# Another order of loads and operand parts around the eight attention pairs of an attention and MLP kernel

**Profiler page.** How to read it: one execution, slowest core, us unless ns; L and a number is a source line. 1 busy time by engine, 2 the same in 40 slices (tenths; PEclk the granted TensorE clock), 3 DMA queues, 4 the chain that set the end, 5 groups by cost and what they waited for, 6 DMA issues and landing times.

```text
span 731.9 us, 15824 instructions
## 1 busy us (share of the span) xinstructions
PE 696.6 (95%) x6328; PEld 615.8 (84%) x6328; DVE 414.6 (57%) x644; ACT 361.8 (49%) x634; POOL 352.1 (48%) x278
## 2 busy tenths in 40 slices
PE   4699999999999969999999999999999999999998
PEld 2466767667777759999999999999999999988886
DVE  7797887978889893442438337243232454845100
ACT  2666765766767717335363245634535446605100
POOL 4468757648678795445565000543554453410000
PEclk9679999999999999999999999999999999999999
DMA  9925774666735501000100000110011001301001
GB/s 235 235 69 136 169 171 123 171 155 157 162 111 124 117 24 59 30 30 29 57 29 1 1 0 1 33 55 30 29 30 56 29 29 43 129 1 73 29 30 43
DMA packets 30445, 55.50 MB, mean 76 GB/s; under 512 B 4656, under 2 KB 18096, under 8 KB 30384
## 3 DMA queue, kind: packets, MB, share of 16 engines
q1 hardware_dynamic: 30000, 54.20, 28.1%
q10 hardware_dynamic: 384, 0.46, 0.3%
HBM read 48.30 MB, written 3.19 MB: 70 GB/s over the span
## 4 chain that ended last, share of the span: by engine, by line
PE 85%; DVE 6%; issue 2%; POOL 1%; ACT 1%; DMA 1%; SPq 0%; DVEq 0%; POOLq 0%
PE pair_bank L1440 14%; PE pair_bank L1441 14%; PE pair_bank L1442 14%; PE pair_bank L1330 8%; PE hot_bank L1350 7%; PE hot_bank L1440 5%; PE hot_bank L1441 4%; PE hot_bank L1442 4%; DVE turned_p L1040 2%; PE bank L1395 2%; PE bank L1350 2%; PE bank L1441 2%; PE bank L1440 2%; PE bank L1442 2%; PE bank L1397 1%
## 5 line engine op out<-in xcount | busy, mean ns | idle before, releaser
L1189 DVE TENSOR_TENSOR u<-hot_bank,u 128x384 f32<-128x384 f32 x80 | 44.4, 556 | 137.0 <-ACT u L697 127.9
L697 ACT ACTIVATE u<-pair_bank 128x384 f32<-128x384 f32 x120 | 58.7, 491 | 121.9 <-PE pair_bank L1442 121.8
L739 ACT ACTIVATE prob<-pair_bank,least,matched 128x768 f32<-128x768 f32 x96 | 95.3, 993 | 46.6 <-DVE least L1014 39.0
L1330 PE MATMUL pair_bank<-mk,sq 128*128 128x386 f32 x384 | 94.8, 372 | 12.1 <-ACT prob L739 6.0
L1014 DVE TENSOR_REDUCE least<-pair_bank 128x1 f32<-128x770 f32 x96 | 91.0, 948 | 21.5 <-PE pair_bank L1330 20.8
L1040 DVE STREAM_TRANSPOSE turned_p<-prob 128x768 f32<-128x768 f32 x96 | 92.8, 967 | 11.7 <-PE bank L1350 11.3
L1330 PEld LDWEIGHTS pair_bank<-mk,sq 128*128 128x128 f32 x384 | 69.2, 200 | 35.3 <-issue 16.9
L1440 PE MATMUL pair_bank<-y_hi,g_hi 128*128 128x384 f32 x240 | 80.8, 337 | 0.0
L562 POOL TENSOR_TENSOR g_sum<-g_raw,g_raw 128x256 f32<-128x256 f32 x20 | 18.1, 907 | 111.5 <-PE hot_bank L1442 111.5
L575 POOL TENSOR_TENSOR g_raw_lo<-g_raw,g_hi 128x768 fp32r<-128x768 f32 x20 | 38.2, 1910 | 64.7 <-ACT g_hi L697 64.7
L1350 PE MATMUL hot_bank<-turned_p,v_rep 32*64 32x192 f32 x1152 | 57.7, 328 | 2.5 <-issue 1.7
(11 more groups left out here) (184 smaller groups left out, 1831.5 us busy)
## 6 DMA issues: line engine op xcount, KB each, us to landing
qk_raw<-in_qk SPq DMA_DIRECT2D x31, 384.0 KB, 6.9
v_rep<-in_v SPq DMA_DIRECT2D x48, 192.0 KB, 4.6
w_raw<-in_w SPq DMA_DIRECT2D x16, 256.0 KB, 3.8
sq<-sq SPq DMA_DIRECT2D x16, 192.0 KB, 3.3
inverse_all<-inverse_rows SPq DMA_DIRECT2D x16, 192.0 KB, 3.4
wo_raw<-in_wo SPq DMA_DIRECT2D x12, 256.0 KB, 3.4
out<-out_sb SPq DMA_DIRECT2D x12, 256.0 KB, 2.0
wo_raw<-in_wo SPq DMA_DIRECT2D x4, 512.0 KB, 8.7
```

Of the source, the lines that this page charges most:

```text
L697: return act.activation(dst, src, ACT.Copy)
L739: act.activation(chunks(prob[k % 2][:, :]), scored[:, :, 0:HALF], ACT.Exp, bias=least[:, k:k + 1], scale=matched[:, k:k + 1], accum_out=ro ...
L1189: dve.tensor_tensor(acc, src, acc, ALU.add).then_inc(done, 1)
L1330: mm = pe.matmul(pair_bank[k % 2][:, kc, 0:HALF + MARKS], sq[hd][:, part, q0:q0 + 128], mk[hd][:, part, kc, :], start=(part == 0), stop=(p ...
```

**Timings so far.**

| | before |
|---|---|
| span, profiled execution | 731.9 us (its own time 733.77 us) |
| TensorE busy | 696.6 us, 95% |
| VectorE busy | 414.6 us, 57% |
| ScalarE busy | 361.8 us, 49% |
| GpSimd busy | 352.1 us, 48% |
| chain that ended last | PE 85%, DVE 6%, issue 2%, POOL 1%, ACT 1%, DMA 1% |
| 0 to 30 us | PE busy 16.27, PE clock 0.92, DMA engines 0.97 busy |
| 249 to 266 us | PE busy 15.05, DVE 16.41, POOL 17.00, ACT 7.27 |
| 262 to 272 us | PE busy 4.86, DVE 9.97, POOL 10.00, ACT 0.98 |
| GpSimd before B11's low parts (245.85 us) | idle 4.21 us, for ACT's high part |
| TensorE before T3's first product (271.21 us) | idle 4.29 us, released by DVE's attention output (L1046), the first of which starts at 270.46 us |
| T3's products on the chain, 271.87 to 272.83 us | 0.32 us each; those of B11 at 252 us start 0.17 to 0.18 us apart |

**Reference program.**

```python
# q, k, v: 2 x 8 heads x 768 x 64; 6 hash bits per row; f32 throughout
q_bits = (q @ proj > 0); k_bits = (k @ proj > 0)
mask = bucket(q_bits)[:, None] == bucket(k_bits)[None, :]
scores = where(mask, q @ k.T / sqrt(64), -1e9)
attn = softmax(scores) @ v                     # per head
x = attn.transpose(0, 2, 1, 3).reshape(1536, 512)
h = ((x @ w1) * (x @ w2)) @ w3 @ w_out         # w1, w2: 512 x 1024; w_out: 1024 x 512
out = (sigmoid(h @ w_gate) * (h @ w_val)) @ w_out2
```

**Patch.**

- Loads: the projection goes ahead of half of head 0's raw data on ScalarE's queue; raw data of heads 2 and 3 go ahead of most of the weights.
- Heads 0 and 1: the doubled copy of q is made by ScalarE (a second activation) instead of a DMA; head 0's k parts are made by GpSimd instead of VectorE; a small copy on ScalarE stands ahead of head 0's q. Bits and code of head 2 come one step later.
- TensorE's filler transposes: 22, 10 and 14 (a new one, behind head 0's one-hot rows) instead of 10 and 14.
- Behind the last pair: T3's low parts go from VectorE to GpSimd, B22's high parts from GpSimd to ScalarE, and VectorE scales the attention outputs ahead of T1's low parts instead of behind them.

```diff
@@ -56,7 +56,7 @@
 
 SCALE = 1.0 / float(np.sqrt(D))
 PEN = float(2 ** 60)
-WARM = (10, 14)
+WARM = (22, 10, 14)
 
 
 
@@ -71,7 +71,7 @@
 SUM_AT = {T1: 1, T3: 2, T2: 3, T4: 4}
 LOW_ORDER = (B11, T3, T1, B22, T2, B21, T4)
 X_HI_ORDER = ((T2, 0), (T2, 1), (T1, 0), (T1, 1), (B21, 0), (B21, 1), (T4, 0), (T4, 1))
-X_LOW_ORDER = ((T3, 0), (T3, 1), (T2, 0), (T2, 1), (T1, 0), (T1, 1), (B21, 0), (B21, 1), (T4, 0), (T4, 1))
+X_LOW_ORDER = ((T2, 0), (T2, 1), (T1, 0), (T1, 1), (B21, 0), (B21, 1), (T4, 0), (T4, 1))
 PAIRS1, PAIRS3 = KF // 2, KF2 // 2
 
 
@@ -108,6 +108,7 @@
         shift = at("shift", [128, 1], F32, CONST + 1408)
         zeros = at("zeros", [128, 1, 1], F32, CONST + 1440)
         least = at("least", [128, STEPS], F32, CONST + 1024)
+        scratch = at("scratch", [128, 1], F32, CONST + 1152)
         matched = at("matched", [128, STEPS], F32, CONST + 1088)
         hot = at("hot", [128, 2, D], F32R, XLO + 35 * KB)
         q_scale = at("q_scale", [128, 1], F32, XLO + 35 * KB + 512)
@@ -238,7 +239,7 @@
         def sem(name):
             return ctx.enter_context(nc.semaphore(name))
 
-        first_parts, first_marked = sem("first_parts"), sem("first_marked")
+        first_parts, first_k, first_marked = sem("first_parts"), sem("first_k"), sem("first_marked")
         zeroed, consts_ready, proj_loaded = sem("zeroed"), sem("consts_ready"), sem("proj_loaded")
         shift_loaded, scales_set, hot_set = sem("shift_loaded"), sem("scales_set"), sem("hot_set")
         pattern_set, marks_zeroed = sem("pattern_set"), sem("marks_zeroed")
@@ -268,7 +269,7 @@
         x_sum4_begun, x_t2_taken = sem("x_sum4_begun"), sem("x_t2_taken")
         x_hi_early, x_low_early = sem("x_hi_early"), sem("x_low_early")
         x_hi_done, x_ready = sem("x_hi_done"), sem("x_ready")
-        x_t3_done, x_b11_done = sem("x_t3_done"), sem("x_b11_done")
+        x_t3_done, x_b11_done, x_t3_low = sem("x_t3_done"), sem("x_b11_done"), sem("x_t3_low")
         h_hi_done, h_ready = sem("h_hi_done"), sem("h_ready")
         wp_hi_done, wp_ready = sem("wp_hi_done"), sem("wp_ready")
         x2_mm, x2_kept, sums_done = sem("x2_mm"), sem("x2_kept"), sem("sums_done")
@@ -349,7 +350,8 @@
                 eng.wait_ge(q_lo_done, n)
                 eng.wait_ge(k_lo_done, n)
             else:
-                eng.wait_ge(first_parts, 3)
+                eng.wait_ge(first_parts, 1)
+                eng.wait_ge(first_k, 2)
 
         def mark(eng, n, done):
 
@@ -368,6 +370,8 @@
                 if n > 2:
                     split_done(sp, n - 3)
                     sp.wait_ge(bits_done, n - 2)
+                if n in (3, 4):
+                    sp.wait_ge(doubled[n - 3], 16)
                 head = slice(D * (n % 2), D * (n % 2) + D)
                 for rows in (UP, DOWN):
                     sp.dma_start(raw(n)[rows, :, :], qk_d[n // 2, head, :, :]).then_inc(raw_loaded[n % 3], 16)
@@ -411,8 +415,8 @@
 
             def pair(p):
 
-                double_q(2 * p + 1)
                 if p > 0:
+                    double_q(2 * p + 1)
                     write_rows(p)
                     spread_rows(p)
                 if p + 2 < PAIRS:
@@ -440,16 +444,15 @@
 
             sp.dma_start(raw(0)[UP, :, :], qk_d[0, UP, :, :]).then_inc(raw_loaded[0], 16)
             load_raw(1)
+            load_raw(2)
             load_wo1(0)
             load_w3(0, 0)
-            double_q(0)
-            load_raw(2)
             load_wo1(1)
-            load_w3(0, 1)
+            load_raw(3)
             load_wo1(2)
             load_wo1(3)
+            load_w3(0, 1)
             load_v(0)
-            load_raw(3)
             for p in range(PAIRS - 1):
                 pair(p)
             double_q(HEADS - 1)
@@ -630,6 +633,11 @@
                 pool.wait_ge(x_sums_done, 2)
                 pool.wait_ge(x_done, 2 * (PAIRS - 2))
                 x_sum(T2, T3, B11, ALU.add)
+                for side in range(2):
+                    pool.wait_ge(x_t3_done, side + 1)
+                    pool.wait_ge(x_sums_done, side + 3)
+                    pool.tensor_tensor(x_low(T3, side), x_raw(T3, side), x_high(T3, side).bitcast(F32),
+                                       ALU.subtract).then_inc(x_t3_low, 1)
                 pool.wait_ge(hot_mm, 2 * HEADS)
                 pair_raw_low(0, 0)
                 for side in range(2):
@@ -641,8 +649,6 @@
                 pool.wait_ge(s_done, STEPS * PAIRS)
                 pool.wait_ge(x_sums_done, 4)
                 x_sum(T1, B22, T2, ALU.subtract)
-                for side in range(2):
-                    rounded(x_high(B22, side), x_raw(B22, side)).then_inc(x_hi_early, 1)
                 for side in range(2):
                     pool.wait_ge(x_hi_early, side + 1)
                     pool.wait_ge(x_sums_done, side + 5)
@@ -663,6 +669,13 @@
                 pool.memset(mk[hd][:, 0, :, HALF:HALF + MARKS].bitcast(F32), 0.0).then_inc(marks_zeroed, 1)
                 pool.memset(mk[hd][UP, 1, :, HALF:HALF + MARKS].bitcast(F32), 0.0).then_inc(marks_zeroed, 1)
             pool.wait_ge(marks_zeroed, 4)
+            landed(pool, 0)
+            pool.tensor_tensor(k_part(0, ALL, 0), chunks(raw(0)[:, 1, :]),
+                               k_scale[:, :].rearrange("p (a b) -> p a b", a=1).broadcast_to([128, KC, HALF]),
+                               ALU.mult).then_inc(first_k, 1)
+            pool.wait_ge(first_k, 1)
+            pool.tensor_tensor(k_part(0, UP, 1), chunks(raw(0)[UP, 1, :]), k_part(0, UP, 0).bitcast(F32),
+                               ALU.subtract).then_inc(first_k, 1)
             for p in range(PAIRS - 1):
                 pair(p)
             last_pair()
@@ -788,6 +801,8 @@
                         keep_x(p - 1, 3)
                     if first and k == 2:
                         hot_q_rows(1)
+                        act.wait_ge(q_hi_odd, 1)
+                        act.activation(q_part(1, UP, 1), raw(1)[UP, 0, :], ACT.Copy, scale=SCALE).then_inc(doubled[1], 16)
                     if first and k == 3:
                         hot_k_rows(1)
                     if not last and k == 4:
@@ -817,12 +832,14 @@
                         pair_raw_high(1, 1)
 
 
+            act.dma_start(pr[:, :, :], proj_d[:, :, :]).then_inc(proj_loaded, 16)
             act.dma_start(raw(0)[DOWN, :, :], qk_d[0, UP, :, :]).then_inc(raw_loaded[0], 16)
-            act.dma_start(pr[:, :, :], proj_d[:, :, :]).then_inc(proj_loaded, 16)
             for hf in range(2):
                 act.dma_start(shift[64 * hf:64 * hf + 64, :], shift_d[:, :]).then_inc(shift_loaded, 16)
             act.wait_ge(scales_set, 4)
+            copy(scratch[:, :], q_scale[:, :])
             q_high(0)
+            act.activation(q_part(0, UP, 1), raw(0)[UP, 0, :], ACT.Copy, scale=SCALE).then_inc(doubled[0], 16)
             hot_q_rows(0)
             hot_k_rows(0)
             exp(0, 0)
@@ -886,6 +903,8 @@
             x_operand_high(T1, 0)
             kept1(0, 0, 1, u_x)
             x_operand_high(T1, 1)
+            for side in range(2):
+                copy(x_high(B22, side), x_raw(B22, side)).then_inc(x_hi_early, 1)
             kept2(0, 0, 0, u_x)
             kept2(0, 0, 1, u_x)
             kept4(0, 0, 0, u_x)
@@ -1049,11 +1068,7 @@
 
             def x_operand_low(q, side):
 
-                if q == T3:
-                    dve.wait_ge(x_t3_done, side + 1)
-                    dve.wait_ge(x_sums_done, 3 + side)
-                else:
-                    dve.wait_ge(x_hi_done, X_HI_ORDER.index((q, side)) + 1)
+                dve.wait_ge(x_hi_done, X_HI_ORDER.index((q, side)) + 1)
                 if q == T2:
                     dve.wait_ge(x_sums_done, 5 + side)
                     dve.wait_ge(x_sum4_begun, 1)
@@ -1105,7 +1120,7 @@
                         code(1)
                     if first and k == 3:
                         mark(dve, 1, first_marked)
-                    if first and k == 4:
+                    if first and k == 5:
                         code(2)
                     if k == 8 and not last:
                         code(2 * p + 3)
@@ -1152,15 +1167,9 @@
                     dve.wait_ge(pattern_set, n)
             dve.wait_ge(hot_set, 2)
             dve.tensor_copy(hot[:, :, :], summed[:, :, :]).then_inc(hot_set, 1)
-            dve.wait_ge(scales_set, 4)
-            landed(dve, 0)
-            dve.tensor_scalar(k_part(0, ALL, 0), chunks(raw(0)[:, 1, :]), k_scale[:, :], None,
-                              ALU.mult).then_inc(first_parts, 1)
             dve.wait_ge(shift_loaded, 32)
             code(0)
-            dve.wait_ge(first_parts, 1)
-            dve.tensor_tensor(k_part(0, UP, 1), chunks(raw(0)[UP, 1, :]), k_part(0, UP, 0).bitcast(F32),
-                              ALU.subtract).then_inc(first_parts, 1)
+            landed(dve, 0)
             dve.wait_ge(q_hi_even, 1)
             dve.tensor_tensor(q_part(0, DOWN, 0), raw(0)[DOWN, 0, :], q_part(0, DOWN, 0).bitcast(F32),
```

(11 more changed lines are left out.)

**After the run.** Change in run time: -1.6%.

The kernel went from 733.5 to 722.8 us (medians of four runs each; 721.86 to 723.71 after), a ratio of 0.9837 with a 95% interval of 0.981 to 0.9865. The profiled executions have spans of 731.9 and 719.9 us, 12.0 us apart.

What follows compares the result with a forecast made beforehand. TensorE was taken as the chain from the two moved stretches on, so their savings come off the end: 733.2 - 3.2 (lead-in) - 7.5 (tail) = 722.5 us, with 718.5 to 726.5 for eight in ten.

Steps and rivals of the forecast that it cites:

- the term put highest: Behind the last pair: attention's outputs scaled from 262 us instead of 270.46, T3 starting near 263.7 instead of 271.21; 7.5 us.
- The tail: From the last pair to the MLP's first products: 7.5 us earlier T3, about 1.5 more from faster products, about 1.5 given back; 7.5 us.
- The full clock: T3's first products, at 0.32 us each (half B11's rate), would no longer be slow after so short a gap; about 1.5 us gained.
- The later low parts of T1: Behind the last pair: T1's low parts, now behind the outputs and slowed by GpSimd, give back about 1.5 us.
- The front: Lead-in to the first pair: first scores start at 15.0 to 15.5 us instead of 18.57; counted as 3.2 us.
- the projection's place: At the start: with the projection issued first, bits start near 7.5 us instead of waiting until it lands at 10.49.
- The copy of q for head 1: First pair: ScalarE's copy removes a DMA wait at 33.51 us, but the marks end only 0.7 us earlier; worth 0 by itself.
- The other side: Delayed exponentials and kept products, crowded-out weights and later T1 sums make T2 and T3 wait: about 734.5 us; slower given 0.02.

**Why the prediction was right, and where two of its terms were not.**

The time was forecast at 722.5 us, within 718.5 to 726.5, and was 722.8 us. The main cause of the gain, and the term put highest, is that attention's last outputs no longer wait in VectorE's list, so the two banks that T3's products need are free when TensorE comes to them. Before, TensorE idled 4.29 us ahead of T3; after, not at all, and the stretch from the last pair's end to the output of B22's products fell from 29.33 to 22.00 us. With only the edits behind the last pair the kernel took 728.4 us against 735.05, and that stretch 21.65 us. It is not one edit that does it. With the outputs put back behind T1's low parts the kernel took 722.8 us, with T3's low parts put back on VectorE 722.0 us, and with both put back 727.9 us, with the idling at 3.20 us again. Either edit clears VectorE's list in time, with B22's high parts on ScalarE in each of these runs. Moving those alone (both others put back) took the stretch from 29.33 to 28.24 us.

- **The tail, forecast 7.5 us, measured 7.33 by the traces.** Its size was right by terms that offset. T3 was to start 7.5 us earlier; measured from the last pair's end it started 5.81 us earlier (14.95 us behind it against 20.76). The step that failed was that T2's products would be done and T3 start at 263.7 us on the time scale of the kernel before. The last pair's values ended about where it had them, at 262 us on that scale, but T2's products then took 3.35 us, with a pause of 0.87 us in them, so that T3 started at 265.4. The full clock was to give 1.5 us; it gave 1.52 (T3's start to B22's output took 8.57 us at a granted clock of 0.81, then 7.05 at 1.00). The later low parts of T1 were to give 1.5 us back; they gave back nothing, as they took 3.90 us in all and T1's products started right behind T3's, at 262.83 us.
- **The front, forecast 3.2 us, measured 4.67 in the two profiles.** First scores were to start at 15.0 to 15.5 us, 3.1 to 3.6 earlier. In the profile of the kernel after they start at 14.53, in three more executions with the same front at 15.76 to 16.40, so about 2.9 earlier in the mean. The last pair's end came 5.6 us earlier in the mean of the same executions. So the start was about as forecast, and the term is too small for what came behind the first scores. That the projection's place matters was right: put behind the raw data again, bits start at 9.09 us and not 6.80, and first scores at 18.19 us. By what way was only half seen: head 0's code waits for the small load of the shift, and that too came 3.2 us later (13.76 us against 10.53).
- **The copy of q for head 1, forecast as worth nothing by itself.** This step failed. It was priced against the marks of the kernel before, 0.7 us earlier than the DMA, while the rest of the front was moved forward by about 3 us. The DMA did not move along: with that copy made by a DMA again, it landed at 32.0 us against 33.05 before, while the marks of head 1 were ready at 30.25 us against 32.79. Scores waited for it some 2.3 us and started at 32.54; in the four executions with ScalarE's copy they started at 28.22 to 31.48, 0.1 to 0.2 us behind the marks. So the copy was a part of the front's gain and not 0 beside it. Its price in the kernel's time is not settled: 725.7 us against 722.8 is 2.9 us by the medians, but 1.6 us by the ratios to the kernel before, less than their intervals.
- **The other side (about 734.5 us) did not happen.** ScalarE made B22's high parts at 254.16 us, in a stretch in which it would have waited for TensorE, and T3's low parts (3.61 us) fitted where GpSimd had idled 4.21 us; 1.13 us of idling were left there.

VectorE's work also got shorter where GpSimd paused. The four low parts of T2 and T1 took 9.42 us before and 3.17 and 3.90 us after, when GpSimd idled 1.74 us in waiting for B22's high parts. The GPSIMD Engine Reference of the Trainium skill, section 1, Specifications, says that GpSimd shares its SBUF interface with VectorE, with contention where a VectorE instruction has two SBUF inputs. The trace agrees: the sum for T4, 128 x 768 from two SBUF inputs, took 2.22 us beside a busy GpSimd before, and 0.94 us in a pause of GpSimd with T3's low parts put back on VectorE.

**What to carry to other kernels.**

Where a bank is freed by a short operation, look at what stands ahead of it in its engine's list, and whether its own inputs were there long before: here 270.46 against 263 us. Two edits that shorten the same backlog are one gain and not two, so price them together. When a stretch is moved forward, reprice every DMA wait in it that had lain just behind another wait: here the copy's landing moved by 1.0 us and the marks by 2.5.

**What the runs showed of the hardware that was not expected.**

- The granted clock in the first pair differs between executions of the same front. In the two with the front of before, its mean from 26 to 34 us was 0.66 and 1.00 (0.50 is 1.2 GHz, 1.00 is 2.4 GHz); in the four with the new front it was 0.68, 0.50, 0.50 and 0.69. The last pair's last transpose started at 250.45 and 252.15 us with the old front and at 245.78, 247.06, 245.54 and 244.29 with the new one: 5.6 us apart in the mean, with up to 2.8 us between executions of one front. That spread does not simply follow this clock: of the two with the old front, the one at 1.00 came later. Where it comes from was not found out. A single pair of profiles can't price the front to less than that.
- A load of 0.2 KB came late among larger loads: the shift took 7.5 us from issue to landing with the projection first (up to 8.4 in other executions of that order), and 10.4 us with the projection issued just ahead of it. In the kernel before, also with the projection just ahead but with head 2's raw data issued later, it was 8.9 us. The projection itself (64 KB) took 1.8 us issued first and 7.7 us issued second. Why the shift lost 2 to 3 us, with the same bytes ahead of it in its queue in either order, was not found out.
- The same VectorE operation took from 0.94 to 2.22 us depending on what GpSimd did beside it. With T3's low parts back on VectorE, the operation behind them got 1.2 us shorter that way. That and the 2.70 us in which VectorE had been idle are most of why their 4.65 us cost only 0.65.
